# A second half for the expert stage's output buffer, and the early tile's ReLUs and last weight split moved between engines

### Which function is being tuned?

```python
def _moe2_ref(x, w_skip, w_gate, w1, w2):            # 2304 tokens, D = 512, 8 experts, F = 1024
    do_compute = x @ w_skip > 0
    out = x.copy()
    xc = x[do_compute]
    logits = xc @ w_gate
    e_idx = np.argmax(logits, axis=1)
    probs = softmax(logits)
    gate_w = probs[np.arange(len(xc)), e_idx]
    for e in range(E):
        mask = e_idx == e
        h = np.maximum(xc[mask] @ w1[e], 0.0)
        y[mask] = gate_w[mask, None] * (h @ w2[e])
    out[do_compute] = xc + y
    return out
```

### What was edited?

The output buffer `yo` gets two halves, used in turn by the number of the tile; GpSimd's scatter picks the half by a branch. The semaphore of `put_rows` is raised once before the loop, so that `combine` of tile i waits for `put_rows` of tile i-1 in place of that of tile i. In the early tile both ReLUs move from VectorE to ScalarE, and of the low part of its last weight unit one half stays on VectorE and the other goes to GpSimd, behind the wait for the slot tables.

```diff
@@ -207,7 +207,7 @@
         wL = [sb(f"wL{u}", [P, 4, UC // 4], F32R, c) for u in range(4)]
         x_keep = sb("x_keep", [P, 2, D], F32, c)
         tail = ctx.enter_context(ExitStack())
-        yo = sb("yo", [P, D], F32, tail)
+        yo = sb("yo", [P, 2, D], F32, tail)
         gt = sb("gt", [1, E, NT], F32, tail)
         slot_e = sb("slot_e", [1, NSLOT], F32, tail)
         slot_start = sb("slot_start", [1, NSLOT], F32, tail)
@@ -317,6 +317,8 @@
         ex_lo = sem("ex_lo")
         ex_lo3 = sem("ex_lo3")
         ex_lo3_early = sem("ex_lo3_early")
+        ex_lo3_half = sem("ex_lo3_half")
+        relu_early = sem("relu_early")
         tx_done = sem("tx_done")
         xg_hi = sem("xg_hi")
         xg_lo = sem("xg_lo")
@@ -643,6 +645,9 @@
 
 
             pool.wait_ge(slots_ready, 1)
+            pool.wait_ge(ex_hi, 4)
+            pool.tensor_tensor(wL[3][:].rearrange("p c n -> p (c n)")[:, UC // 2:UC], raw_set(3, 1)[:, UC // 2:UC],
+                               f32(wH[3][:]).rearrange("p c n -> p (c n)")[:, UC // 2:UC], ALU.subtract).then_inc(ex_lo3_half, 1)
             for tt in range(TT):
                 pool.wait_ge(x_stored[tt], 32 * NB)
 
@@ -676,10 +681,10 @@
                     bounds_check=TOKENS - 1, oob_is_err=False,
                 ).then_inc(gathered, 16)
 
-            def put(rows_of_tile):
+            def put(half, rows_of_tile):
                 pool.indirect_dma_start(
                     out=out, out_offset=bass.IndirectOffsetOnAxis(ap=rows_of_tile[:, 0:1], axis=0),
-                    in_=yo[:], in_offset=None, bounds_check=TOKENS - 1, oob_is_err=False,
+                    in_=yo[:, half, :], in_offset=None, bounds_check=TOKENS - 1, oob_is_err=False,
                 ).then_inc(y_out, 16)
 
             def put_rows(i):
@@ -694,12 +699,14 @@
 
             gather_first()
             pool.wait_ge(ex_lo3_early, 1)
+            pool.wait_ge(ex_lo3_half, 1)
             pool.sem_inc(ex_lo3, 1)
             pool.wait_ge(sets_ready, 1)
             n = pool.value_load(tab_n[0:1, 0:1], min_val=2, max_val=NTILE_MAX)
             new = pool.value_load(tab_new[0:1, 1:2], min_val=0, max_val=1)
             pool.wait_ge(y_done, 1)
-            put(idx_early)
+            pool.sem_inc(put_set, 1)
+            put(0, idx_early)
             split_if_new(1, new, 2)
             gather(2)
             with pool.Fori(1, n) as i:
@@ -707,14 +714,18 @@
 
                 sent = known(pool, 16 * i)
                 done = known(pool, i + 1)
-                put_count = known(pool, i)
+                put_count = known(pool, i + 1)
+                odd = known(pool, i % 2)
                 pool.wait_ge(slots_ready, 1)
                 pool.wait_ge(y_out, sent)
                 put_rows(i)
                 pool.wait_ge(slots_ready, 1)
                 pool.wait_ge(put_set, put_count)
                 pool.wait_ge(y_done, done)
-                put(rows_put)
+                with pool.If(odd):
+                    put(1, rows_put)
+                with pool.Else():
+                    put(0, rows_put)
                 sets = pool.value_load(tab_sets[0:1, ds(i + 1, 1)], min_val=1, max_val=E + 1)
                 new = pool.value_load(tab_new[0:1, ds(i + 1, 1)], min_val=0, max_val=1)
                 split_if_new(i + 1, new, sets)
@@ -852,6 +863,7 @@
                 act.wait_ge(ex_lo, 3 * i + 3)
                 if isinstance(i, int) and i == 0:
                     act.wait_ge(ex_lo3_early, 1)
+                    act.wait_ge(ex_lo3_half, 1)
                 else:
                     act.wait_ge(ex_lo3, i + 1)
                 act.sem_inc(ex_hi, 4)
@@ -874,6 +886,9 @@
             turn_rows(NT - TT + 2, 2)
             for tt in range(1, TT):
                 gate_sum(NT - TT + tt, tt)
+            for hf in range(2):
+                act.wait_ge(g1_done, hf + 1)
+                act.activation(hid[:, hf, :], psS[:, hf, :], ACT.Relu).then_inc(relu_early, 1)
             hidden_hi(0, 0)
             hidden_hi(0, 1)
 
@@ -1189,7 +1204,8 @@
             def combine(i, gate):
                 dve.wait_ge(g2_done, 2 * i + 2)
                 dve.wait_ge(staged, i + 1)
-                dve.scalar_tensor_tensor(yo[:], psT[:, 1, :], gate.bitcast(F32),
+                dve.scalar_tensor_tensor(yo[:, ds(i % 2, 1), :].rearrange("p o d -> p (o d)"),
+                                         psT[:, 1, :], gate.bitcast(F32),
                                          x_keep[:, ds(i % 2, 1), :].rearrange("p o d -> p (o d)"),
                                          ALU.mult, ALU.add).then_inc(y_done, 1)
 
@@ -1202,16 +1218,14 @@
                 logits_in(T0 + tt, tt)
                 choose(T0 + tt, tt)
                 file(T0 + tt, tt, NB - 1)
-            relu(0, 0)
             slot_tables()
-            relu(0, 1)
             hidden_lo(0, 0)
             unit_lo(0, 2, 1)
             set_tables()
             hidden_lo(0, 1)
             dve.wait_ge(ex_hi, 4)
-            dve.tensor_tensor(wL[3][:].rearrange("p c n -> p (c n)"), raw_set(3, 1),
-                              f32(wH[3][:]).rearrange("p c n -> p (c n)"), ALU.subtract).then_inc(ex_lo3_early, 1)
+            dve.tensor_tensor(wL[3][:].rearrange("p c n -> p (c n)")[:, 0:UC // 2], raw_set(3, 1)[:, 0:UC // 2],
+                              f32(wH[3][:]).rearrange("p c n -> p (c n)")[:, 0:UC // 2], ALU.subtract).then_inc(ex_lo3_early, 1)
 
             dve.wait_ge(sets_ready, 1)
             n = dve.value_load(tab_n[0:1, 0:1], min_val=2, max_val=NTILE_MAX)
@@ -1451,7 +1465,10 @@
                 last.then_inc(tx_done, 1)
 
             def transpose_hidden(i, hf):
-                pe.wait_ge(relu_done, 2 * i + hf + 1)
+                if isinstance(i, int) and i == 0:
+                    pe.wait_ge(relu_early, hf + 1)
+                else:
+                    pe.wait_ge(relu_done, 2 * i + hf - 1)
                 for m in range(4):
                     last = pe.transpose(psS[:, 2 + hf, m * P:(m + 1) * P], hid[:, hf, m * P:(m + 1) * P], ident[:])
                 last.then_inc(th_done, 1)
@@ -1488,6 +1505,7 @@
                     pe.wait_ge(ex_lo, 3 * i + 3)
                 elif isinstance(i, int) and i == 0:
                     pe.wait_ge(ex_lo3_early, 1)
+                    pe.wait_ge(ex_lo3_half, 1)
                 else:
                     pe.wait_ge(ex_lo3, i + 1)
                 product(y, hidH[:, hf], wL[2 + hf], stop=(hf == 1)).then_inc(g2_done, 1)
```

### What does the profiler show before the change?

One profiled execution on the slowest core, in us unless ns is written; L12 is line 12 of the kernel. 1 busy time (PEld: TensorE's weight loads), 2 busy tenths in 40 slices (PEclk: granted clock), 3 DMA queues, 4 the chain that ended last, 5 costly groups with the idle time before them and its releaser, 6 DMA issues.

```text
span 614.0 us, 11594 instructions
## 1 busy us (share of the span) xinstructions
PE 582.3 (95%) x3394; PEld 493.1 (80%) x3394; DVE 391.0 (64%) x1105; ACT 241.2 (39%) x594; POOL 242.2 (39%) x299
## 2 busy tenths in 40 slices
PE   8999999999979999999999999999999987888883
PEld 6677777777758998998998999999899865666662
DVE  4776766767671121785587388387479876577771
ACT  4675766757662122112112112111312531666661
POOL 4767566675651110231222022032123332166664
PEclk9999999999998999999999999999999999999997
DMA  6333424345211302001000100200204312998600
GB/s 170 95 110 109 142 83 136 114 105 143 85 46 52 114 1 104 1 1 70 35 1 36 68 0 0 103 0 0 103 1 177 149 69 69 421 408 330 248 18 16
DMA packets 42458, 60.37 MB, mean 98 GB/s; under 512 B 25709, under 2 KB 29933, under 8 KB 39232
## 3 DMA queue, kind: packets, MB, share of 16 engines
q1 hardware_dynamic: 40576, 57.60, 27.8%
q0 software_dynamic: 1856, 2.44, 1.2%
HBM read 50.36 MB, written 11.45 MB: 101 GB/s over the span
## 4 chain that ended last, share of the span: by engine, by line
PE 78%; issue 5%; DVE 4%; DMA 3%; POOL 3%; ACT 2%; SPq 2%; POOLq 1%; DVEq 1%; ACTq 0%
PE psS L1398 37%; PE psS L1253 12%; PE psT L1305 8%; PE psT L1440 8%; PE psO L1283 7%; PE psS L1440 4%; POOL wL L633 2%; DMA rows<-token_list 2%; POOL raw L661 1%; DMA raw<-wexp 1%; DVE wL L1107 1%; PE psS L1461 1%; DMA qbd<-qT 1%; ACT prob L736 0%; ACT wH L835 0%
## 5 line engine op out<-in xcount | busy, mean ns | idle before, releaser
L1398 PE MATMUL psS<-xsH,WH 128*128 128x384 f32 x432 | 146.1, 338 | 4.2 <-DVE xsL L976 3.0
L1398 PE MATMUL psS<-xsH,WL 128*128 128x384 f32 x432 | 144.9, 335 | 0.0
L1398 PE MATMUL psS<-xsL,WH 128*128 128x384 f32 x432 | 144.9, 335 | 0.0
L625 POOL TENSOR_TENSOR hL<-hmax,hH 128x384 fp32r<-128x384 f32 x36 | 43.8, 1218 | 208.0 <-ACT hH L800 198.2
L985 DVE SCALAR_TENSOR_TENSOR dot_junk<-xo,w9b 128x512 bf16<-128x512 f32 x135 | 104.9, 832 | 0.0
L1253 PE MATMUL psS<-kd,qbd 128*128 128x512 f32 (+7 forms) x320 | 90.9, 416 | 1.4 <-ACT prob L736 1.2
L557 POOL TENSOR_SCALAR prob<-prob,rinv 128x576 f32<-128x576 f32 (+2 forms) x144 | 78.2, 560 | 33.7 <-DVE rinv L917 33.6
L1398 PEld LDWEIGHTS psS<-xsH,WH 128*128 128x128 f32 x432 | 81.2, 188 | 4.9 <-POOL WL L562 3.2
L922 DVE TENSOR_REDUCE nmax<-psS 128x1 f32<-128x576 f32 (+2 forms) x144 | 64.2, 484 | 31.5 <-PE psS L1253 28.3
L1398 PEld LDWEIGHTS psS<-xsL,WH 128*128 128x128 f32 x432 | 81.4, 188 | 0.2
L1398 PEld LDWEIGHTS psS<-xsH,WL 128*128 128x128 f32 x432 | 81.4, 188 | 0.0
(11 more groups left out here) (179 smaller groups left out, 827.3 us busy)
## 6 DMA issues: line engine op xcount, KB each, us to landing
raw<-wexp SPq DMA_DIRECT2D x24, 1024.0 KB, 8.7
wst<-wpack SPq DMA_DIRECT2D x16, 384.0 KB, 4.3
kraw<-kT SPq DMA_DIRECT2D x16, 288.0 KB, 3.3
qbd<-qT SPq DMA_DIRECT2D x32, 144.0 KB, 3.6
out<-xo SPq DMA_DIRECT2D x18, 256.0 KB, 2.1
x_rows<-xo SPq DMA_DIRECT2D x18, 256.0 KB, 2.3
vd<-v_main SPq DMA_DIRECT2D x16, 256.0 KB, 2.9
w9b<-w SPq DMA_DIRECT2D x1, 2304.0 KB, 9.9
```

Source lines behind the costliest of these rows:

```text
L625: pool.tensor_tensor(hL[:, j, :], hmax[j % 2][:], f32(hH[:, j, :]), ALU.subtract).then_inc(h_lo, 1)
L1398: last = pe.matmul(psS[:, m, 0:TB], w_up(wb, m, kc, j), xb[:, kc, :], start=(kc == 0 and r == 0), stop=(kc == DC - 1 and r == 2))
```

### How fast was the old version?

| | us |
|---|---|
| median of 3 runs | 620.25 (617.16 to 620.32) |
| the profiled execution, its own time | 616.26 |
| its span in the profile | 614.0 |
| TensorE busy | 582.3 (95%) |
| VectorE busy | 391.0 (64%) |
| GpSimd busy | 242.2 (39%) |
| ScalarE busy | 241.2 (39%) |

### What happened to the run time?

Faster: a run takes 0.9% less time than it did.

With the change the kernel takes 612.46 us (median of 14 runs, 610.52 to 615.69), the kernel before beside it 617.65 us (median of 14, the three runs behind the 620.25 us above among them). The ratio is 0.991, with a 95% interval from 0.9892 to 0.9929: 5.2 us faster, where 9.0 were forecast. The profiled execution took 610.91 us, its span is 609.1 us.

What follows compares the result with a forecast made beforehand. The prediction took TensorE to set the pace of the loop, with its waits behind the ReLU on the path. Its terms summed as 8.2 - 1.5 + 1.3 + 1.0 = 9.0 us saved, or 611.2 us, between 607.0 and 615.5.

Steps and rivals of the forecast that it cites:

- the gain in the loop: Expert loop: with two halves the combine moves up and TensorE's long waits behind the ReLU go, 8.2 us saved.
- the price set against it: Expert loop: GpSimd's new branch takes back part of the gain, 1.5 us given back.
- the term of the early tile: Early tile: half of VectorE's 2.27 us last split and the second ReLU go, some 1.7 us, counted as 1.3.
- the term of the end: Kernel end: last combine no longer waits 2.65 us for the row copy, but scatter still follows it; about 1.0 us saved.
- The strongest way to the other side: Loop: GpSimd's scatter, branch, split and gather become the pace, giving about 622 us; chance of slower 0.04.

### Why was the prediction right in its way and too large in its size?

The forecast was 611.2 us, 607.0 to 615.5; 612.46 were measured. The gain is 5.2 us for the 9.0 forecast. That the time came so near is in part luck: the forecast started from 620.25 us, the median of three runs, and the median of 14 is 617.65, from which 9.0 us less would be 608.65. Of the four terms, the gain in the loop had the right mechanism, the price set against it was too small, the term of the early tile had the wrong sign, and the term of the end was 0.4 us too large.

The main cause of the gain is the one forecast. With one output buffer, VectorE's combine waited until GpSimd had copied the row numbers of the same tile, and the next tile's ReLU and TensorE's transposes stood behind it. With two halves that wait is gone: TensorE's matmuls waited 9.2 us behind ReLUs in the loop before, and none after. Each of a tile's four weight units is split in a high and a low part; VectorE makes the low parts of units 0 to 2, GpSimd that of unit 3. In the loop the time from the start of VectorE's split of unit 1 to that of unit 2, between which the combine lies, fell from 5.41 us (560.88 to 566.29) to 3.46 us (559.94 to 563.40), 1.95 us a tile. The halves alone, without the changes in the early tile, took 612.2 us, 0.9897 of the kernel before, as much as the whole change with 0.991.

The step that failed was the price of what GpSimd does at the same time. The forecast took 1.5 us off in all, for a branch on GpSimd, and let TensorE set the pace of the loop; the branch was not what cost. The row that counts is another: VectorE's split of unit 0 went from 2.65 to 3.77 us, and the time from its start to that of unit 1 from 3.17 to 4.29 us, so 1.12 us of the 1.95 are given back in each tile. The period fell by 0.83 us, from 14.82 to 13.99. VectorE now runs ahead of where it was, and its split of unit 0 begins 1.6 us before GpSimd's split of unit 3 ends; before, it began 0.5 us before that. GpSimd's split did not move up with the combine as forecast: it begins 6.67 us behind the start of VectorE's split of unit 1, for 6.75 before, since its gather and scatter are held by VectorE's splits in turn (2.79 and 2.32 us, for 1.04 alone; before, only the gather was, with 2.45 us). That VectorE is held while GpSimd's split runs, and that this is the pace, was shown by a run in which GpSimd split only half of the columns in the loop: 607.4 us, 0.9845 of the kernel before for 0.991, or 4 us less, with VectorE's split at 2.29 us in the one tile where the overlap was gone and 2.74 to 2.96 us in the three where it was short. In that run the wait of TensorE for GpSimd's result went too, but taking away that wait alone left the period at 14.00 us. So the loop term, 8.2 less 1.5, or 6.7 us, came out as 4.57 us in tiles 2 to 6. Another 0.53 us were lost in tile 1, where the transposes of the gathered rows began 10.22 us into the tile, for 9.72; why the gather landed later is open.

The Trainium skill, in "SBUF — State Buffer", section "Who interferes with whom", says that a VectorE instruction with two SBUF inputs contends with a GpSimd instruction that reads SBUF. The same page of the Trainium skill, in its section "Summary: rules for kernel authors", says that the second of the two to issue is blocked until the first finishes. The trace agrees, in the sizes to within 0.13 us: overlaps of 1.92, 3.01 and 1.61 us made the split, 2.27 to 2.28 us alone, longer by 1.80, 2.89 and 1.49 us.

The term of the early tile (tile 0, worked on while the slot tables are made) had the wrong sign. Forecast were 1.3 us saved by moving two ReLUs to ScalarE and half of a weight split to GpSimd; the stretch from the matmul that counts the tokens to the first matmul of tile 1 grew from 14.55 to 15.01 us. The half on GpSimd (2.36 us) saved VectorE 1.07 us there (2.27 to 1.20) and cost it 1.80 us in the split of unit 2 that ran beside it (2.27 to 4.07). TensorE waited 2.81 us for that split and then ran at its lower clock level, 1.2 GHz, for some 3 us (granted clock 0.50). With the half put back on VectorE and the ReLUs left on ScalarE, the split took 2.27 us, the clock stayed at 1.00 and the stretch was 13.66 us: the ReLUs alone save 0.9 us of the 1.3, and the half split costs 1.35 us. How much of the 1.35 is the hold and how much the clock was not separated; each stretch is that of one execution. In total time this part was too small to be told from none. Alone, in a kernel with one output buffer, it cost 0.27% (0.03 to 0.52%), but there the loop too ran slower in the profiled execution, at 16.6 us a tile for 14.8.

The term of the end had the right sign: 0.6 us from the last matmul to the end, for 1.0. The strongest way to the other side, that GpSimd's chain becomes the pace through its branch, did not come. In the loop after, 0.94 to 1.06 us lie between the row copy and the scatter, branch and all; before, 0.92 us lay between the combine and the scatter.

### What carries over to other kernels?

When a buffer is doubled, the wait that it removes can be read from the trace, but the engine that is freed moves into other engines' work: look which GpSimd instructions will run when it arrives, and count their overlap with VectorE's operations on two SBUF inputs as lost time for whichever starts second (in the loop here, 1.12 of 1.95 us won in each tile). A piece of elementwise work given to GpSimd "in idle time" was not free here, because VectorE had such an operation in that time: 1.07 us saved cost 1.80.

### What did the runs show of the hardware that was not expected?

- GpSimd's own instructions are held by VectorE's splits in the same way, the preparation of an indirect transfer and tiny copies included: the gather takes 1.04 us alone and 2.43 to 2.79 us behind the start of a split, the scatter 1.04 and 2.2 to 2.3, the copy of 128x2 numbers 0.18 and 2.29. The row copy that the combine waited for in the kernel before stood behind such a held gather: the hold, 2.43 less 1.04 us, is as long as the 1.39 us for which the combine stood idle in tile 3. No run took this hold away by itself.
- GpSimd's split of 128x2048 takes 4.63 us where no VectorE split runs at its start, and took 5.38 us in the kernel before, where it began 0.9 us before the end of one. VectorE does the same in 2.28 us.
- TensorE's clock fell to its lower level in the early tile in all four profiles with the half split on GpSimd, each time after a wait of about 2.8 us; in the three without it, it stayed up in two and fell in one (0.50 from 517 to 519 us, some 4 us later in the stretch, behind a wait of 0.98 us). In this stretch, where TensorE has many gaps, one profile says little about the clock.
